# Folding the two key squares of a windowed attention block into one, inside a kernel that runs attention, a dense MLP and a routed MLP

### What does this kernel compute?

```python
scores = scale * np.matmul(q, k.transpose(0, 1, 3, 2))
rel = pos[:, None] - pos[None, :]
bias = slopes[:, None, None] * (-np.abs(rel).astype(np.float32))[None, :, :]
mask = (rel >= 0) & (rel < window)              # window = 128
scores = np.where(mask, scores + bias[None], -1000000000.0)
scores = scores - np.max(scores, axis=-1, keepdims=True)
attn = np.exp(scores)
attn = attn / (np.sum(attn, axis=-1, keepdims=True) + 1e-09)
return np.matmul(attn, v)
...
g = s * np.maximum(x @ w_in, 0.0) ** 2 + b      # 2304 tokens, 512 -> 2048 -> 512
x = g @ w_out
...
# top 2 of 8 experts by noisy logits; h = relu(x @ w1[e]); out += weight * (h @ w2[e])
```

### What was edited?

For the query blocks from number 4 (counted from 0) on, but not block 9, the two score squares of a head become one: for query q and column c the window allows the own block's key c if c <= q, and the earlier block's key c if c > q. A predicated copy on VectorE does this in PSUM, and the bias is folded in the same way once. Bias, exponentials, division, turning and the copy out then work on 128 columns for each head. Let W be the folded turned weights and W' those with c > q, which GpSimd makes by a product with a triangle of ones; the output is W times the own values plus W' times (earlier values less own values), the difference also made by GpSimd, in place. The scatter of a group of rows is issued behind the GpSimd beats of slots 0 to 14.

```diff
+FOLD = 4
+def folded(n):
+    return n >= FOLD and n % SEQ != 0
+def width_of(n):
+    return P if folded(n) else keys_of(n)[0]
...
+        low_half = sb("low_half", [P, P], F32)
...
# GpSimd
-                pool.wait_ge(rows_blank, E * 16)
+                def keep_below(i):
+                    hp = i % HP
+                    pool.wait_ge(t_copied, i + 1)
+                    both = pT[:, hp, :].rearrange("p (m s c) -> p m s c", m=2, s=2)
+                    pool.tensor_tensor(both[:, 1], both[:, 0],
+                                       low_half[:].rearrange("p (s c) -> p s c", s=1).broadcast_to([P, 2, P]), ALU.mult
+                                       ).then_inc(masked, 1)
+                def values_less(n):
+                    pool.wait_ge(v_in[n % VS], (n // VS + 1) * 16)
+                    pool.wait_ge(pv_done, n)
+                    pool.tensor_tensor(v_sb[:, (n - 1) % VS, :], v_sb[:, (n - 1) % VS, :], v_sb[:, n % VS, :],
+                                       ALU.subtract).then_inc(v_less, 1)
+                def beat(i):
+                    if 0 <= i - TURN < UNITS and folded((i - TURN) // HP):
+                        keep_below(i - TURN)
+                    if i % HP == 0 and i // HP - 1 < NB and folded(i // HP - 1):
+                        values_less(i // HP - 1)
                 for t in range(T1):
-                    scatter(t)
+                    for c in range(C1 + LAG):
+                        if beat_at(t, c) is not None:
+                            beat(beat_at(t, c))
+                        if t >= 1 and c == C1 - 2:
+                            if t == 1:
+                                pool.wait_ge(rows_blank, E * 16)
+                            scatter(t - 1)
+                scatter(T1 - 1)
# ScalarE: exps over width_of(n) columns; copy_t:
+                    if folded(i // HP):
+                        act.activation(pT[:, i % HP, 0:2 * P], t_of(i)[:, 0:2 * P], ACT.Copy).then_inc(t_copied, 1)
+                        return
# VectorE: add_bias (normalise over width_of(n) columns)
+                    if folded(i // HP):
+                        own = i // HP % SEQ % 2 * P
+                        both = s_of(i)[:].rearrange("p (s c) -> p s c", s=2)
+                        above = before[:].bitcast(U16).rearrange("p (s c) -> p s c", s=1).broadcast_to([P, 2, P])
+                        dve.copy_predicated(both[:, :, own:own + P], above, both[:, :, P - own:2 * P - own]
+                                            ).then_inc(selected, 1)
+                        if i == FOLD * HP:
+                            dve.wait_ge(bias_folded, 1)
+                        dve.wait_ge(selected, folded_before(i // HP) * HP + hp + 1)
+                        for s in range(2):
+                            done = dve.tensor_tensor_reduce(
+                                out=x_sc[:, i % XS, s, 0:P], in0=both[:, s, own:own + P],
+                                in1=nbias[:, 2 * hp + s, 2 * P:3 * P], scale=-SCALE, scalar=3.0e38,
+                                op0=ALU.add, op1=ALU.min, accum_out=least[:, hp, s:s + 1])
+                        done.then_inc(biased, 1)
+                        return
...
+                        if t == 0 and c == 1:
+                            dve.tensor_tensor(nbias[:, :, 2 * P:3 * P], nbias[:, :, P:2 * P], nbias[:, :, 0:P],
+                                              ALU.max).then_inc(bias_folded, 1)
# TensorE: transposes over width_of(n) columns; weigh_values:
+                    if folded(n):
+                        pe.wait_ge(masked, folded_before(n) * HP + HP)
+                        pe.wait_ge(v_less, folded_before(n) + 1)
+                        for hp in range(HP):
+                            for j, b in enumerate((n, n - 1)):
+                                for s in range(2):
+                                    done = pe.matmul(o_bank[s * D:(s + 1) * D, hp * P:(hp + 1) * P],
+                                                     v_sb[:, b % VS, hp * P + s * D:hp * P + (s + 1) * D],
+                                                     pT[:, hp, (2 * j + s) * P:(2 * j + s + 1) * P],
+                                                     start=(j == 0), stop=(j == 1))
+                        done.then_inc(pv_done, 1)
+                        return
```

More of the change, by code:

```diff
@@ L8 @@
 F32, F32R, BF16 = mybir.dt.float32, mybir.dt.float32r, mybir.dt.bfloat16
-I32, U32 = mybir.dt.int32, mybir.dt.uint32
+I32, U32, U16 = mybir.dt.int32, mybir.dt.uint32, mybir.dt.uint16
 ALU = mybir.AluOpType
@@ L103, in keys_of, with folded_before @@
     return 2 * P, (0 if i % 2 else P), ((n - 1, n) if i % 2 else (n, n - 1))
+def folded(n):
+    return n >= FOLD and n % SEQ != 0
+def width_of(n):
+    return P if folded(n) else keys_of(n)[0]
+def folded_before(n):
+    return sum(folded(m) for m in range(n))
 def build(nc, a, out):
@@ L250, in build @@
         s_ready = sem("s_ready")
+        selected = sem("selected")
         biased = sem("biased")
+        bias_folded = sem("bias_folded")
+        masked = sem("masked")
+        v_less = sem("v_less")
         exp_done = sem("exp_done")
@@ L324, in build @@
         STEPS = 22
-        CONSTS = 11
+        CONSTS = 12
         WHOLE_AB = T1 * C1
@@ L401, in _ @@
                 consts = ((sb_scale, "scale_bias"), (w_route, "w_route"), (pick, "pick"), (noise, "noise"),
-                                 (before_f, "before"), (iota_e, "iota_e"), (region, "region"),
+                                 (before_f, "before"), (low_half, "low_half"), (iota_e, "iota_e"), (region, "region"),
                                  (iota_g, "iota_g"), (edge, "edge"), (token, "token"),
@@ L616, in exps @@
                 def exps(i):
-                    keys, hp = keys_of(i // HP)[0], i % HP
+                    keys, hp = width_of(i // HP), i % HP
                     act.wait_ge(biased, i + 1)
@@ L1287, in transposes @@
                     for s in range(2):
-                        for j in range(keys_of(i // HP)[0] // P):
-                            at_ = (2 * s + j) * P
+                        for j in range(width_of(i // HP) // P):
+                            at_ = s * P if folded(i // HP) else (2 * s + j) * P
                             done = pe.transpose(t_of(i)[:, at_:at_ + P], x_sc[:, i % XS, s, j * P:(j + 1) * P],
@@ L1583, in constants @@
         "before": np.triu(np.ones((P, P), np.float32), 1),
+        "low_half": np.tril(np.ones((P, P), np.float32), -1),
         "iota_e": np.broadcast_to(experts, (P, BLK1, E)).copy(),
```

### Where does the old version spend its time?

One profiled execution on the slowest core, in us unless ns is written; L12 is line 12 of the kernel. 1 busy time (PEld: TensorE's weight loads), 2 busy tenths in 40 slices (PEclk: granted clock), 3 DMA queues, 4 the chain that ended last, 5 costly groups with the idle time before them and its releaser, 6 DMA issues.

```text
span 1060.5 us, 18048 instructions
## 1 busy us (share of the span) xinstructions
PE 1030.0 (97%) x5786; PEld 899.8 (85%) x5787; DVE 657.0 (62%) x1955; ACT 483.2 (46%) x994; POOL 117.0 (11%) x122
## 2 busy tenths in 40 slices
PE   5799999999999999999999999999999999999997
PEld 4688888988888888889888888888879889889896
DVE  6888767776877776764667755545545435536422
ACT  6776656655556555544445233332323323233211
POOL 0000000200010020020021011311121111111211
PEclk9899999999999999999999999999999999999999
DMA  6556754645554242232374524452423525324312
GB/s 188 167 190 197 236 174 140 196 154 169 175 173 120 90 151 89 70 100 78 114 237 159 179 71 153 125 175 78 160 95 105 189 65 187 127 69 136 113 49 100
DMA packets 76617, 147.08 MB, mean 139 GB/s; under 512 B 12028, under 2 KB 12796, under 8 KB 76416
## 3 DMA queue, kind: packets, MB, share of 16 engines
q1 hardware_dynamic: 67584, 125.95, 38.0%
q0 software_dynamic: 8960, 20.21, 5.5%
HBM read 125.13 MB, written 46.78 MB: 162 GB/s over the span
## 4 chain that ended last, share of the span: by engine, by line
PE 91%; DVE 3%; ACT 2%; issue 2%; DMA 1%; SPq 0%; DVEq 0%; POOL 0%; POOLq 0%; ACTq 0%
PE bank L1322 24%; PE bank L1324 23%; PE bank L1323 23%; PE bank L1473 8%; PE bank L1303 3%; PE bank L1290 2%; PE bank L1269 1%; PE bank L1481 1%; PE bank L1270 1%; PE bank L1417 1%; PE bank L1424 1%; DVE x_sc L858 1%; ACT x_sc L620 1%; PE bank L1341 1%; ACT qk_hi L608 0%
## 5 line engine op out<-in xcount | busy, mean ns | idle before, releaser
L1322 PE MATMUL bank<-w_hi,g_hi 128*128 128x512 f32 x312 | 127.5, 409 | 1.4 <-DVE g_lo L1206 1.2
L1324 PE MATMUL bank<-w_hi,g_lo 128*128 128x512 f32 x312 | 122.7, 393 | 0.0
L1323 PE MATMUL bank<-w_lo,g_hi 128*128 128x512 f32 x312 | 122.0, 391 | 0.0
L678 ACT ACTIVATE relu<-bank 128x384 f32<-128x384 f32 x96 | 47.2, 491 | 151.5 <-PE bank L1324 151.5
L913 DVE SCALAR_TENSOR_TENSOR relu<-relu,sb_scale 128x384 f32<-128x384 f32 x96 | 59.3, 618 | 65.9 <-ACT relu L678 65.7
L542 POOL DMA_INDIRECT rows_scratch<-x,slot x36 | 38.0, 1055 | 504.1 <-DVE x L994 494.9
L779 ACT ACTIVATE g_hi<-bank 128x384 fp32r<-128x384 f32 x56 | 27.5, 491 | 141.6 <-PE bank L1324 141.6
L1173 DVE SCALAR_TENSOR_TENSOR g_lo<-bank,g_hi 128x384 fp32r<-128x384 f32 x56 | 31.2, 556 | 72.6 <-ACT g_hi L779 72.4
L620 ACT ACTIVATE x_sc<-x_sc,least 128x256 f32<-128x256 f32 (+1 forms) x144 | 69.9, 488 | 12.1 <-DVE least L858 11.7
L789 ACT ACTIVATE relu<-bank 128x512 f32<-128x512 f32 x34 | 20.3, 598 | 115.8 <-PE bank L1473 115.8
L907 DVE TENSOR_TENSOR w_now_lo<-stage_a,w_now_hi 128x1024 fp32r<-128x1024 f32 x48 | 58.8, 1225 | 19.2 <-ACT w_now_hi L672 18.9
(11 more groups left out here) (213 smaller groups left out, 2766.3 us busy)
## 6 DMA issues: line engine op xcount, KB each, us to landing
stage_a<-in_w_first SPq DMA_DIRECT2D x92, 256.0 KB, 2.9
stage_a<-in_w_second SPq DMA_DIRECT2D x92, 256.0 KB, 3.1
qk_raw<-in_qk SPq DMA_DIRECT2D x144, 128.0 KB, 2.8
y_scratch<-in_blank SPq DMA_DIRECT2D x13, 768.0 KB, 6.3
stage_b<-in_w_first SPq DMA_DIRECT2D x28, 256.0 KB, 2.9
stage_b<-in_w_second SPq DMA_DIRECT2D x28, 256.0 KB, 3.6
rows_scratch<-in_blank SPq DMA_DIRECT2D x8, 774.0 KB, 6.5
rows<-rows_scratch SPq DMA_DIRECT2D x8, 774.0 KB, 6.7
```

Of the source, the lines that this page charges most:

```text
L678: act.activation(relu[:, (t * C1 + c) % GR, :], h_bank[c % 2][:, 0:TOK1], ACT.Relu).then_inc(relu_ready, 1)
L1322: pe.matmul(psum, lh, rh, start=(first and n == 0), stop=False)
L1323: pe.matmul(psum, lh, rl, start=False, stop=False)
L1324: done = pe.matmul(psum, ll, rh, start=False, stop=(last and n == len(pairs) - 1))
```

### How fast was the old version?

| | us |
|---|---|
| median of three runs | 1062.59 (1062.16 to 1062.61) |
| profiled execution, time | 1062.43 |
| profiled execution, span | 1060.5 |
| TensorE busy in the span | 1030.0 (97%) |
| VectorE, ScalarE, GpSimd busy in the span | 657.0, 483.2, 117.0 |
| 150 to 450 us: TensorE busy | 297.8 of 300 |
| 150 to 450 us: VectorE, ScalarE, GpSimd busy | 218.8, 175.3, 20.3 |
| 40 to 490 us: TensorE idle until the copied weights (L632) came | 2.4, in 7 places, longest 0.7 |
| 40 to 490 us: TensorE idle until the divided weights (L872) came | 2.3, in 4 places |

### What did the forecast say?

TensorE was taken to bound the kernel where the change acts, 297.8 us busy of 300. Terms: -11.4 us from turns, +6 from the handover (8 less some 2), sum -5.4, so 1057.0 us; range 1051.5 to 1063.0.

### What happened to the run time?

Slower: a run takes 1.9% more time than it did.

| | kernel before | changed kernel |
|---|---|---|
| median | 1062.38 us (1061.86 to 1062.61, 4 runs) | 1081.74 us (1080.39 to 1084.12, 4 runs) |
| ratio, with 95% interval | | 1.0187 (1.0175 to 1.0199) |
| span of the profiled execution | 1060.5 us | 1080.2 us |
| last result copy of the dense MLP starts (first of a pair) | 560.89 us | 581.25 us |

The account below looks back on a forecast made before the run.

Parts of the forecast that it names:

- The gain: TensorE's turns: two of four go in each of 52 units, 0.22 us each, 11.4 us saved.
- it cost nothing that shows, as said: VectorE's predicated copy: about repaid by the halved bias and division, and falls in slack.
- The scatters start some 2 us later and end well before the rows are overwritten: GpSimd's scatters of row groups: start some 2 us later, end before rows are overwritten; no time in the sum.
- The handover: Before values products, GpSimd's triangle product: 0.8 us idle in each of ten blocks, 8 us, less some 2 already there.
- as estimated: GpSimd's triangle product, 256 columns with two inputs: 0.6 to 0.9 us, estimated from its casts.
- The clock: TensorE between 150 and 450 us: granted clock of 1.00; no loss in the sum.
- VectorE was said to have slack: Beside TensorE, where the change acts: VectorE and ScalarE have room; no time in the sum.
- The rival named as strongest: Triangle product 1.5 us or more beside VectorE: TensorE stands 18.5 us in all, 1067.7 us; chance of slower overall 0.15.

### Why was the prediction wrong?

The main cause: the change put new work on GpSimd at two places where TensorE's fixed order had no slack, ahead of each product of the values and ahead of the scatters that free the MLP's result tile. With both GpSimd products left out (the output then differs) the folded kernel took 1048.65 us; with them 1081.74. TensorE's idle time between 55 and 600 us rose from 4.5 to 26.9 us, and 6.8 us went to a lower clock behind the idle stretches. Of these, 12.7 us idle and 3.4 of clock belong to the products of the values, 7.2 and 3.4 to the scatters, and 5.3 idle to divided weights that came late.

- **The gain was right.** Two turns less in each of 52 units were reckoned at 11.4 us, from four turns that take 0.60 us together, counted as 0.44. Two take 0.38, a saving of 0.22 in each unit, and the folding without the two GpSimd products was 13.4 us faster than before, some 2 us of it from waits that it removed. In that run the predicated copy (425 ns) was there, so it cost nothing that shows, as said.
- **"The scatters start some 2 us later and end well before the rows are overwritten" was the step that failed worst.** The sum gave it no term, and it cost about 10.6 us. I took their present start for the start of slot 14. In the kernel before the second group went out at 289.16 us, two slots earlier than the triangle product behind which they now stand (they start at 315.43, with copies that follow at 327.21 instead of 312.50). In the changed kernel TensorE stood 7.2 us behind the scatters and lost 3.4 more to the clock. Late scatters alone, in the otherwise untouched kernel before, cost 13.8 us, 9.7 of it idle and 3.4 clock.
- **The handover was seen, and mis-sized.** I expected TensorE to stand 0.8 us in ten places for the triangle product, 8 us. It was 12.7 us in nine, up to 2.5, and 3.4 of clock: 8.1 more than its term. GpSimd's 846 ns were as estimated; what I left out is that the copy feeding it stands behind two exponentials in ScalarE's order, and those behind VectorE's bias, which GpSimd itself had made late: in the worst place a division on VectorE one beat earlier took 1.96 us beside GpSimd's two operations and 0.48 without them, and the exponentials waited 1.56 us against none. With the copy ahead of the exponentials the wait for the triangle product fell to 2.2 us and the time to 1067.69 us; with the values product moved about 2.7 us back it vanished, and the time was 1062.41 us. A shorter step that began later did not help: with the triangle product on VectorE (417 ns), 1.5 us after its input was there, the kernel took 1081.37 us.
- **The clock had no term.** The prediction took the clock as 1.00 throughout. Behind idle stretches of 2.2 to 3.7 us it fell to 0.50 and cost 1.7 us each of four times. So a wait of 2.5 us cost about 4.2.
- **VectorE was said to have slack.** Its total had; its instructions were held while GpSimd worked (an addition on two elements 1.25 us instead of 0.16), and TensorE waited 5.3 us for divided weights. Without the value difference, the second GpSimd operation in a row, 0.6 us of the 5.3 were left and the kernel took 1071.53 us.
- **The rival named as strongest** (a triangle product of 1.5 us or more) did not happen; the kernel became slower by other ways.

The sum of what was measured: -11.4 from the turns, +22.4 more idle, +6.8 clock, gives +17.8 us; the dense MLP ended 20.4 later. The remaining 2.6 us are not assigned. The parts are not additive either: added to the folded kernel that has neither, the triangle product costs 22.9 us, the value difference 1.8, and both together 33.4.

The gain is to be had. With the triangle product on VectorE, the copy ahead of the exponentials and the values product behind the first product of its slot, the kernel took 1047.96 us, 0.9862 (0.9844 to 0.9879) of the kernel before. Of its 13.9 us, 3.9 come with the later values product even where nothing is folded (1057.71 us), so that the folding is worth about 10 on top of that move.

### What carries over to other kernels?

When TensorE is full and its order fixed, price a new step between two engines by the distance from the end of its input to the moment the consumer wants it, and read for that which instructions stand ahead of the input in its producer's order; an engine's total slack did not show it here. When work is put into an idle engine's order, look up in the trace when its present work really starts: what now stands behind the new work is delayed too, and may free a buffer. Look also at what the new work does to the engine beside it: here it lengthened a VectorE instruction, and that delayed the bias, the exponentials and the copy for which the new work itself waits. Before making such a step faster, try to move its consumer: one product moved about 2.7 us back was worth 19.3 us here, a step twice as fast but begun 1.5 us after its input nothing.

### What did the runs show of the hardware?

- The granted clock of TensorE fell to 0.50 behind idle stretches as short as 2.2 us and, in the changed kernel, each fall cost 1.7 us. The length of the stretch did not decide it alone: behind 2.22 us in the changed kernel the clock fell, behind 2.57 us with the copy first, 2.96 us in the kernel before with late scatters and 2.98 us with the scatters split it did not. The values product of 32 matmuls took 3.49 us behind such a fall and 1.97 elsewhere. The Trainium skill, page "TensorE: Matmul & The Clock Gate", Part 1, says that the throttled state is the default and that activity releases it; the rows agree, with 0.50 from 97 to 100 us, behind an idle stretch that ended at 97.13, and 1.00 again from 101 us on.
- A VectorE instruction held by GpSimd is lengthened in the trace, not shown as waiting: 0.16 us became 1.25, and its mean over 51 (90 to 490 us) was 284 ns against 170. A small instruction that is long in a few places is the sign to look for.
- GpSimd's product of 128x256 with a broadcast operand took 0.72 us at 96.15, where VectorE's division began behind it and was lengthened, and 1.00 us at 212.03, where a VectorE instruction was already under way; the same product on VectorE took 0.42.
